# Three changes of order on the transfer queue and ScalarE, and fewer relayed waits of TensorE, in a channel attention with two MLPs

## What was changed

It does five things. Where a turn of the queue has both, a tile's load now stands ahead of the store of x. The silu table of ScalarE is loaded by a one-column activation right behind the last sine. The relays go from 77 (each step from 4 to 41 and from 48 to 86) to 21: steps 4, 5, 9, 13, ... 41, then 44, 45, 46, 48, 49, 52, 60, 68, 76 and 84. For those at steps 44 to 46 `hidden` and two calls of `output1` take a relay. The high part of the fourth weight piece is made behind the exponentials and the two copies of the transposed scores, no longer ahead of them.

```diff
-    RELAYS = [*range(4, M1 - 2), *range(M1 + 4, ALL - 1)]
+    RELAYS = [4, *range(5, M1 - 2, 4), M1, M1 + 1, M1 + 2, M1 + 4, M1 + 5, *range(M1 + 8, ALL - 1, 8)]
...
                     if s == 3:
+                        if t + 2 < T1 + T2:
+                            load_form(t + 2)
                         if t <= T1:
                             store_x(t - 1)
-                        if t + 2 < T1 + T2:
-                            load_form(t + 2)
...
-                split_piece(3)
                 for k in range(KC):
                     act.wait_ge(max_ready, k + 1)
                     nc.scalar.activation(e[:, k, :], scores[:, k, :], ACT.Exp, bias=neg_max[:, k:k + 1],
...
                     nc.scalar.activation(eT_hi[:, k, :], eT_ps[k], ACT.Copy).then_inc(eT_hi_ready, 1)
+                split_piece(3)
                 nc.scalar.activation(row_max[:, 0:1], ones[:, 0:1], ACT.Sin).then_inc(sin_loaded, 1)
...
                 sine(M1 - 1)
+                act.wait_ge(tau_landed, 16)
+                nc.scalar.activation(neg_max[:, 0:1], tau_col[:, 0:1], ACT.Silu).then_inc(silu_loaded, 1)
                 silu_ps(M1)
...
-                def hidden(i, q):
+                def hidden(i, q, relay=0):
...
-                                          i in (1, 5) and j == 0, True)
+                                          i in (1, 5) and j == 0, True, relay if j == 1 else 0)
...
-                hidden(3, M1 - 1)
+                hidden(3, M1 - 1, RELAY_AT[M1][0])
...
-                output1(M1 - 2, (3, 4))
+                output1(M1 - 2, (3, 4), (RELAY_AT[M1 + 1][0], 5))
...
-                hidden(3, M1 + 1)
+                hidden(3, M1 + 1, RELAY_AT[M1 + 2][0])
```

More of the change, by code:

```diff
@@ L258, in channel_attention_two_mlps @@
         sqrt_loaded = sem("sqrt_loaded")
+        silu_loaded = sem("silu_loaded")
         xf_part_ready = sem("xf_part_ready")
```

## The program it belongs to

```python
def _attn_ref(q, k, v, tau):
    qn = q / (np.linalg.norm(q, axis=1, keepdims=True) + 1e-06)
    kn = k / (np.linalg.norm(k, axis=1, keepdims=True) + 1e-06)
    s = kn.transpose(0, 2, 1) @ qn / tau          # 256 x 256, summed over the tokens
    s = s - s.max(-1, keepdims=True)
    a = np.exp(s)
    a /= a.sum(-1, keepdims=True) + 1e-09
    return (v @ a).astype(np.float32)

x = _attn_ref(q, k, v, tau).reshape(6016, 256)
h = x @ moe_w_in                                  # 256 -> 2048
x = (h * np.cos(h)) @ moe_w_out                   # 2048 -> 256
h = x @ moe2_w_in
y = (h * (1.0 / (1.0 + np.exp(-h)))) @ moe2_w_out # silu
```

## Baseline

| | before |
|---|---|
| median of 3 runs | 1022.63 us |
| the profiled execution's own time | 1022.75 us |
| its span | 1021.0 us |
| TensorE busy | 1012.0 us (99%) |
| VectorE busy | 922.4 us (90%) |
| ScalarE busy | 790.8 us (77%) |
| GpSimd busy | 41.0 us (4%) |
| mean granted clock of TensorE | 1.00 |
| TensorE's share of the chain that ended last | 90% |
| matmuls | 8430 |

### Its profile

The page is one execution under the profiler, slowest core; times in us unless marked ns, Lnnn a source line. Parts: engine busy times, 40 slices in busy tenths (PEclk is TensorE's granted clock), DMA queues, the critical chain, the costliest instruction groups (busy, mean ns, idle before and its releaser), DMA issues.

```text
span 1021.0 us, 20538 instructions
## 1 busy us (share of the span) xinstructions
PE 1012.0 (99%) x8430; PEld 1003.9 (98%) x8430; DVE 922.4 (90%) x996; ACT 790.8 (77%) x863; POOL 41.0 (4%) x109
## 2 busy tenths in 40 slices
PE   9999999999999999999999999999999999999998
PEld 9988999999999999999999999999999999999998
DVE  7979989999999999998886899999999999999962
ACT  7878878878788788787777777877877877877753
POOL 0046100000000000000000000000000000000000
PEclk9999999999999999999999999999999999999999
DMA  8830012230330312305146411011011011012000
GB/s 279 290 115 21 1 57 63 84 145 2 145 140 7 144 53 94 145 1 197 42 152 251 167 61 43 1 43 43 1 42 43 2 42 42 3 41 79 22 1 37
DMA packets 20155, 80.19 MB, mean 79 GB/s; under 512 B 2016, under 2 KB 6368, under 8 KB 19040
## 3 DMA queue, kind: packets, MB, share of 16 engines
q1 hardware_dynamic: 20064, 78.91, 22.1%
HBM read 49.81 MB, written 29.10 MB: 77 GB/s over the span
## 4 chain that ended last, share of the span: by engine, by line
PE 90%; DVE 3%; DMA 2%; ACT 2%; issue 2%; SPq 0%; DVEq 0%; ACTq 0%
PE banks L1557 30%; PE banks L1560 30%; PE banks L1561 30%; DMA qk_raw<-qk 1%; DVE sq_sum L1053 1%; DMA w_raw<-w_in 1%; DMA form<-v_tiles 0%; DVE qk_lo L1047 0%; ACT qk_hi L556 0%; ACT work L626 0%; DVE work L1149 0%; DVE g_lo L1206 0%; DVE g_lo L1154 0%; ACT h1w L609 0%; DVE h1w L1118 0%
## 5 line engine op out<-in xcount | busy, mean ns | idle before, releaser
L1557 PE MATMUL banks<-g_hi,w1out 128*128 128x256 f32 (+1 forms) x736 | 205.8, 280 | 1.7 <-DVE g_lo L1206 1.0
L1560 PE MATMUL banks<-g_lo,w1out 128*128 128x256 f32 (+1 forms) x736 | 206.4, 280 | 0.0
L1561 PE MATMUL banks<-g_hi,w1out 128*128 128x256 f32 (+1 forms) x736 | 205.4, 279 | 0.0
L1557 PE MATMUL banks<-xf_hi,h1w 128*128 128x256 f32 (+1 forms) x638 | 178.7, 280 | 0.9 <-DVE work L1149 0.4
L1560 PE MATMUL banks<-g_lo,o2w 128*128 128x256 f32 (+1 forms) x640 | 179.5, 280 | 0.0
L1557 PE MATMUL banks<-xf_hi,h2w 128*128 128x256 f32 (+1 forms) x640 | 178.4, 279 | 1.1 <-ACT banks L655 1.1
L1557 PE MATMUL banks<-g_hi,o2w 128*128 128x256 f32 (+1 forms) x640 | 178.5, 279 | 0.0
L1561 PE MATMUL banks<-g_hi,o2w 128*128 128x256 f32 (+1 forms) x640 | 178.4, 279 | 0.0
L1560 PE MATMUL banks<-xf_lo,h2w 128*128 128x256 f32 (+1 forms) x640 | 178.3, 279 | 0.0
L1561 PE MATMUL banks<-xf_hi,h2w 128*128 128x256 f32 (+1 forms) x640 | 178.3, 279 | 0.0
L1560 PE MATMUL banks<-xf_lo,h1w 128*128 128x256 f32 (+1 forms) x638 | 177.6, 278 | 0.0
(11 more groups left out here) (177 smaller groups left out, 2351.1 us busy)
## 6 DMA issues: line engine op xcount, KB each, us to landing
w_scr<-w_split SPq DMA_DIRECT2D x8, 2048.0 KB, 9.4
qk_raw<-qk SPq DMA_DIRECT2D x23, 512.0 KB, 4.5
h2w<-w_scr SPq DMA_DIRECT2D x4, 1792.0 KB, 7.8
o2w<-w_scr SPq DMA_DIRECT2D x4, 1792.0 KB, 8.2
form<-v_tiles SPq DMA_DIRECT2D x11, 512.0 KB, 4.9
x_scr<-xo SPq DMA_DIRECT2D x11, 512.0 KB, 3.0
form<-x_scr SPq DMA_DIRECT2D x11, 512.0 KB, 4.2
y_tiles<-xo SPq DMA_DIRECT2D x11, 512.0 KB, 5.0
```

Source lines behind the costliest of these rows:

```text
L1557: nc.tensor.matmul(out, w_hi, m_hi, start=start, stop=False, skip_group_check=True)
L1560: nc.tensor.matmul(out, w_hi, m_lo, start=False, stop=False, skip_group_check=True)
L1561: return nc.tensor.matmul(out, w_lo, m_hi, start=False, stop=stop, skip_group_check=True)
```

## A guess before measuring

TensorE was taken to bound the kernel. The terms -2.2 - 1.1 - 1.2 - 1.4 + 0.8 give -5.1 us, less some 0.4 us of slow pace: 1018.0 us, range 1015.8 to 1021.5.

## Measured

The edit hardly moved the run time (-0.29%).

| | before | after |
|---|---|---|
| median | 1022.91 us (8 runs, 1021.55 to 1024.32) | 1019.47 us (8 runs, 1017.54 to 1024.80) |
| ratio to before | | 0.9971, 95% interval 0.9958 to 0.9984 |
| the profiled execution's own time | 1022.75 us | 1024.79 us |

The change makes the kernel 0.3% faster, and its runs now lie 7.3 us apart, not 2.8 us. All eight have a granted clock of 1.00. The profiled execution is one of the two longest of the eight; it shows what the long ones lose.

The account below looks back on a forecast made before the run.

Parts of the forecast that it names:

- That TensorE bounds the kernel, at two paces of one clock: Whole kernel: TensorE busy for 99% of the span, at 112.7 or 116.7 ns a matmul, both at granted clock 1.00.
- Loads ahead of stores: At TensorE's 0.97 us stall at 144.24: the load starts some 2 us earlier, giving about 1.4 us back.
- The silu table, loaded ahead of the border of the MLPs: Around 560 to 595 us: loaded in ScalarE's wait, it gives 1.1 us of stall and 1.2 us of slow pace back.
- The copy of the fourth weight piece: Before the wait at 86.37: the 1.04 us copy enters a busy chain, delays later ScalarE work, and loses 0.8 us.
- The relays: Across both MLPs: dropping 56 relays at 0.04 us each saves 2.2 us, if the quick pace holds.
- 0.4 us of slow pace between them: Between the remaining relays: some 0.4 us of the gain is lost to TensorE's slow pace.
- if the quick pace holds without them, as it did from 516 to 559: Condition on the 2.2 us saving: TensorE stays quick without relays, as in the relay-free stretch from 516 to 559 us.
- the slow pace sets in by itself soon after each relay and stays: Rival: slow for four or eight steps, over some 600 of 800 us, costing 21 us, for 1038 us; slower given 0.05.

## Looking back

### Why the prediction was right in its range and too good by 1.5 us

**The cause of the outcome.** The gain is the load order (a tile's load ahead of the store) and the early silu table. With these two alone the kernel takes 1019.43 us (ratio to the kernel before 0.9959, 0.9945 to 0.9972), at least as much as the whole change wins: 1019.47 us (0.9971, 0.9958 to 0.9984). The relays, the short waits of TensorE for a signal from GpSimd, add nothing to that by being fewer, though 56 fewer at 0.04 us should save 2.2 us. The saving is given back to a slower pace of TensorE in the second MLP, where product 6 of the hidden layer starts too close behind ScalarE's copy `s1`, for which it waits. With product 6 put 0.68 us later at two of the four steps of each tile (s = 3 and s = 0), and nothing else changed, the kernel takes 1017.23 us (0.9938, 0.9925 to 0.9952), 3.4 us less by the ratios, and its five runs lie 1.3 us apart, where the eight of the change lie 7.3 us apart. Put later at s = 3 alone it does not help (0.9985, 0.9976 to 0.9994), as the close meeting then comes at s = 0.

**That TensorE bounds the kernel, at two paces of one clock.** Right. Matmuls come every 113.3 or every 117.8 ns, both at a granted clock of 1.00, its full level (2.4 GHz). The prediction read 112.7 and 116.7 ns from whole stretches; the difference between the two paces is 4.5 ns in the timeline, not 4.0.

**Loads ahead of stores, forecast at -1.4 us.** Right, -1.65 us in the trace: the second relay followed the first by 10.24 us, not 11.89 us, and VectorE no longer waits for the tile.

**The silu table, loaded ahead of the border of the MLPs, forecast at -1.1 us of waiting and -1.2 us of slow pace.** Right: -2.44 us in the trace from step 41 to 48, across the border, and -2.54 us with no relay at the border at all. The wait itself had brought the slow pace. The Trainium skill, "ScalarE: Activation LUTs", section "What ACT_TABLE_LOAD costs", puts a load at about 1283 ns; the trace agrees, with 1.28 us. The same section adds a drain of about 1380 ns to each switch. This trace shows no such drain: the sine ended 0.02 us ahead of the load at 552.09, and the next activation started 1.29 us after the load's start.

**The copy of the fourth weight piece, moved behind the exponentials and forecast at +0.8 us.** Wrong: it costs nothing that can be seen. From the activation for `k_norm` to the relay at step 4 it is 80.10 us with the copy moved, 80.28 us with it put back, 79.99 us before. The slip of ScalarE was forecast rightly (VectorE's subtraction begins 0.77 us later), but that subtraction was taken to last as long as before. It takes 1.03 us instead of 1.84 us and ends at the same time, as in both kernels it ends 0.82 us behind GpSimd's two subtractions, which the moved copy does not delay. The Trainium skill, "GPSIMD Engine Reference", section "1. Specifications", says that GpSimd shares its SBUF interfaces with VectorE, and that instructions of VectorE with two SBUF inputs contend with it. This one has two, and the trace agrees, with 1.84 us against 1.03 us.

**The relays, forecast at -2.2 us, less 0.4 us of slow pace between them.** The price of a relay, 0.04 us, was right: 27 fewer in the first MLP gave 1.10 us, and in the second, with product 6 later at s = 3 and s = 0, steps 48 to 84 took 343.04 us, against 344.21 us before. The failed step is the 0.4 us: the ratios with and without the later product 6 put what the close meetings cost, slow pace and waits of 0.07 us together, at 3.4 us. The condition "if the quick pace holds without them, as it did from 516 to 559" was read from the end of the first MLP and carried over to the second. In the first, ScalarE waits for TensorE ahead of `s1`, 51.8 us in 36 times between 150 and 516 us of the trace before; in the second no such wait is listed between 600 and 957 us, so ScalarE comes to `s1` late and any time that TensorE gains brings it closer to `s1`. There each 0.04 us had also been distance: 0.17 us lay between the end of `s1` and product 6 at s = 3 before, 0.09 to 0.10 us after. In the profiled execution the slow pace then held for 202 us and cost 7.7 us; over eight runs, all at a granted clock of 1.00, the times go from 1017.5 us, as if it had cost almost nothing, to 1024.8 us. Only the one of 1024.79 us was profiled with this kernel, so that the others differ by how long the slow pace held is likely and not shown. The sparse relays alone, with the loads and the silu table as before, give 1021.46 us (0.9989, 0.9977 to 1.0000), and there the slow pace held for only 8.8 us of the second MLP's steps 51 to 83.

**Why the sum came out in the range all the same.** In part by luck. The copy's 0.8 us was not lost, the loads and the table gave 0.4 us more than forecast, and both hid part of the slow pace. Two of the eight runs, at 1024.8 us, lie above the range.

**The rival, "the slow pace sets in by itself soon after each relay and stays".** Its second half happened: once slow, TensorE stayed slow to the next relay, up to 48 us. Its first half did not: with eight steps between relays and product 6 kept at 0.19 us or more from `s1`, no slow stretch came between step 52 and step 84. In the same execution product 6 of the last step, 87, which had not been moved, met `s1` at 0.10 us, and the slow pace came there.

**What stays open.** Why a narrow meeting brings the slow pace is not shown. Between 600 and 960 us it followed every distance of 0.15 to 0.16 us that was met at the quick pace (8 of 8, in two kernels) and none of 0.17 us or more. At 0.09 to 0.10 us, with a visible wait of 0.07 us, it followed in 5 of 5 cases in the changed kernel's profile, and in 1 of 9 each in two others. In the last step, past 960 us, it followed at 0.09 to 0.11 us in 6 of 6 kernels and at 0.15 us in 2 of 2, but in the kernel before, at 0.13 us, the quick pace was back within 1 us. What tells these apart was not found, and each kernel's counts are from one execution. Nor was it tried whether the distance alone does it or what else ScalarE does at that moment.

### What to carry to other kernels

A wait that costs 0.04 us and seems to do nothing may be holding an engine at a safe distance from its suppliers: before thinning such waits, measure in the trace how far behind each supplier its consumer starts, at the narrowest step of the loop. Where a stream of matmuls has two paces at one granted clock, look for the first matmul of the slow stretch and for what it had just waited for, even where the profile lists no wait; and removing lateness at one step hands it on to the next, so all narrow steps have to be moved together. Time the parts of a bundled change alone: two of the parts here carried the whole gain, and the fewer relays added nothing to it. And read the granted clock of every run before a spread is put down to the kernel: here single runs at 0.998 took 1.1 to 3.7 us longer than the median of the same kernel's runs at 1.00.

### What the runs showed of the hardware

TensorE runs 256-column matmuls, each with its own weight load, at 113.3 or at 117.8 ns, at a granted clock of 1.00 in both, and keeps either pace for tens of microseconds: 48.4 us at the longest slow stretch, 76 us and more at the quick one. It fell to the slow one after a wait of 1.10 us, after waits of 0.07 us, and after meetings with no visible wait at a distance of 0.15 us; at relays, whose extra time is 0.04 us, it came back to the quick one every time in these traces.

Some runs have a mean granted clock of 0.998, not 1.00. Of 21 runs of the kernel before that were timed together, the three at 0.998 took 1024.94 to 1025.61 us and the 18 at 1.00 took 1022.03 to 1023.88 us.

A two-input subtraction of VectorE on 128 x 768 float32 took 1.84 us where its first 1.0 us lay beside a subtraction on GpSimd, and 1.03 us where only its first 0.2 us did. In nine profiles it ended 0.81 or 0.82 us behind GpSimd's, whenever it had begun.
